# Mish as sigmoid, arctan and sine, in pairs of slices: moving the gate of an MLP from VectorE to ScalarE

**Trace summary.** One profiled execution on the slowest core, in us unless ns is written; L12 is line 12 of the kernel. 1 busy time (PEld: TensorE's weight loads), 2 busy tenths in 40 slices (PEclk: granted clock), 3 DMA queues, 4 the chain that ended last, 5 costly groups with the idle time before them and its releaser, 6 DMA issues.

```text
span 1092.9 us, 14137 instructions
## 1 busy us (share of the span) xinstructions
PE 1004.8 (92%) x4632; PEld 794.4 (73%) x4632; DVE 741.2 (68%) x1183; ACT 396.3 (36%) x690; POOL 448.1 (41%) x328
## 2 busy tenths in 40 slices
PE   7898899999988899898999877899999999999998
PEld 5676677777766676676677655688888888888887
DVE  7879999999999999999998999621121211213111
ACT  3143234333433333334334544432333332233322
POOL 6636544444444444434442445723323333332332
PEclk9998899999999989989999999999999999999999
DMA  7511011111111101101102021000000000000000
GB/s 282 202 59 40 5 44 44 43 43 46 44 60 47 48 19 66 48 16 60 67 1 87 16 72 58 1 1 1 29 0 29 0 22 7 0 29 0 29 1 29
DMA packets 9537, 46.22 MB, mean 42 GB/s; under 512 B 1184, under 2 KB 1312, under 8 KB 6432
## 3 DMA queue, kind: packets, MB, share of 16 engines
q1 hardware_dynamic: 9504, 45.82, 11.6%
HBM read 41.09 MB, written 4.72 MB: 42 GB/s over the span
## 4 chain that ended last, share of the span: by engine, by line
PE 56%; DVE 24%; issue 12%; ACT 4%; DMA 2%; POOL 1%; SPq 0%; DVEq 0%; POOLq 0%; ACTq 0%
PE acc L1036 16%; PE h L1022 9%; PE h L1024 9%; PE h L1023 9%; PE acc L1040 8%; DVE hidden L835 6%; DVE hidden L826 5%; DVE hidden L867 3%; DVE hidden L846 2%; DVE at_sb L791 2%; PE y_ps L1004 2%; ACT hidden L539 2%; DVE hidden L839 1%; PE a_ps L976 1%; DVE hidden L858 1%
## 5 line engine op out<-in xcount | busy, mean ns | idle before, releaser
L418 POOL TENSOR_TENSOR g_sb<-hidden,g_sb 128x512 fp32r<-128x512 f32 x192 | 265.2, 1381 | 618.8 <-ACT g_sb L522 611.2
L1036 PE MATMUL acc<-g_sb,w_sb 128*128 128x512 f32 x1152 | 310.6, 405 | 25.6 <-ACT g_sb L522 24.9
L1036 PEld LDWEIGHTS acc<-g_sb,w_sb 128*128 128x128 f32 x1152 | 212.5, 192 | 76.7 <-ACT g_sb L522 32.9
L874 DVE SCALAR_TENSOR_TENSOR hidden<-h,hidden 128x512 f32<-128x512 f32 x96 | 66.4, 692 | 294.9 <-ACT hidden L568 290.2
L1022 PE MATMUL h<-x_sb,w_sb 128*128 (+1 forms) x576 | 239.5, 416 | 0.2
L1024 PE MATMUL h<-x_sb,w_sb 128*128 (+1 forms) x576 | 232.2, 403 | 0.0
L1023 PE MATMUL h<-x_sb,w_sb 128*128 (+1 forms) x576 | 232.0, 403 | 0.0
L555 ACT ACTIVATE hidden<-hidden 128x512 f32<-128x512 f32 x96 | 60.7, 632 | 349.9 <-DVE hidden L839 349.9
L1040 PE MATMUL acc<-g_sb,w_sb 128*128 128x512 f32 x576 | 163.8, 392 | 0.6 <-POOL g_sb L418 0.4
L568 ACT ACTIVATE hidden<-h 128x512 f32<-128x512 f32 x96 | 57.4, 598 | 254.7 <-PE h L1024 254.7
L1024 PEld LDWEIGHTS h<-x_sb,w_sb 128*128 128x128 f32 x576 | 112.5, 195 | 25.1
(11 more groups left out here) (116 smaller groups left out, 1011.0 us busy)
## 6 DMA issues: line engine op xcount, KB each, us to landing
ring<-loads SPq DMA_DIRECT2D x22, 1152.0 KB, 5.1
x_sb<-weights SPq DMA_DIRECT2D x16, 384.0 KB, 6.1
ring<-weights SPq DMA_DIRECT2D x16, 384.0 KB, 3.0
out<-x_sb SPq DMA_DIRECT2D x5, 768.0 KB, 3.3
hidden<-loads SPq DMA_DIRECT2D x1, 1152.0 KB, 9.1
x_sb<-loads SPq DMA_DIRECT2D x1, 1152.0 KB, 11.2
out<-ring SPq DMA_DIRECT2D x3, 256.0 KB, 2.1
u_sb<-u_rows SPq DMA_DIRECT2D x1, 192.0 KB, 2.5
```

The costliest lines, as they stand in the source:

```text
L418: nc.gpsimd.tensor_tensor(g_sb[:, par, 1, :], q_sb[:, par, :], g_sb[:, par, 0, :].bitcast(F32), ALU.subtract).then_inc(g_rest, 1)
L1036: nc.tensor.matmul(acc[c][:, :], w_sb[:, part, f, DM + c * P:DM + (c + 1) * P], g_sb[:, i, 0, :], start=f == 0 and part == 0, stop=False)
```

**Timings so far.**

| what | value |
|---|---|
| time, median of 3 runs | 1094.98 us (1093.95 to 1095.83) |
| span of the profiled execution | 1092.9 us |
| TensorE busy | 1004.8 us (92%) |
| VectorE busy | 741.2 us (68%) |
| ScalarE busy | 396.3 us (36%) |
| GpSimd busy | 448.1 us (41%) |
| ScalarE, Exp of a slice from PSUM (L539) | mean 590 ns |
| ScalarE, Ln of a slice (L555) | mean 632 ns |
| ScalarE, rounding of a gated slice (L522) | mean 620 ns |
| VectorE passes of the gate | L826 1079, L867 1127, L835 999, L839 730, L858 692, L846 mean 764 (600 to 700 us) ns |
| 186 to 287 us: busy TensorE, VectorE, ScalarE; clock | 94.19, 98.64, 39.54 of 101 us; 0.94 |
| 590 to 690 us: the same | 78.98, 92.05, 50.42 of 100 us; 0.94 |
| 800 to 900 us: the same | 100.00, 21.69, 32.35 of 100 us; 1.00 |

**Reference program.**

```python
def _attn_ref(r, k, v, w, u):                 # (4, 8, 768, 48) each
    for t in range(S):
        kt, vt, rt = k[:, :, t], v[:, :, t], r[:, :, t]
        cur = einsum('bhd,bhe->bhde', u[None] * kt, vt)
        y[:, :, t] = einsum('bhd,bhde->bhe', rt, state + cur)
        state = w[None, :, :, None] * state + einsum('bhd,bhe->bhde', kt, vt)

def _moe_ref(x, w_in, w_out):                 # x (3072, 384), w_in (384, 2048), w_out (2048, 384)
    h = x @ w_in
    sp = np.where(h > 20.0, h, np.log1p(np.exp(np.minimum(h, 20.0))))
    return (h * np.tanh(sp)) @ w_out

def _moe2_ref(x, w_in, w_out):
    h = np.maximum(x @ w_in, 0.0)
    return h * h @ w_out
```

**Patch.** The gate is computed in another way: with s = sigmoid(h), tanh(softplus(h)) = (s / sqrt(2)) (sin(2 arctan(1 - s) + pi/4) + 1 / sqrt(2)), so that ScalarE does a sigmoid, an arctan and a sine for each slice and VectorE two passes. The sigmoid stands in another function table than arctan and sine, so ScalarE works on two slices at a time and loads each table once for a pair. The ups run three slices ahead of the downs, and the attention units four ahead of their tile's own. VectorE takes over from ScalarE: the rounding of x for tiles 1 to 5, the copying out of tiles 0 to 4, the rounding of the second MLP's weights and the rounding of the second MLP's x.

```diff
-AHEAD = 3
+AHEAD = 4
+LAG = 3
...
         def steps_of(j):
-            return [(s, j if s < FT - 2 else j + 1, (s + 2) % FT) for s in range(FT)]
+            return [(s, j if s < FT - LAG else j + 1, (s + LAG) % FT) for s in range(FT)]
...
+            def sigmoid(j, f):
                 t = FT * j + f
                 i = f % 2
                 act.wait_ge(up, t + 1)
                 if not (isinstance(t, int) and t < 2):
 
                     act.wait_ge(act_done, t - 1)
+                nc.scalar.activation(n_sb[:, i, :], h_ps[i][:, :], ACT.Sigmoid).then_inc(sigmoid_done, 1)
+
+            def angle(j, f):
...
+                act.wait_ge(h_used, t + 1)
+                nc.scalar.activation(n_sb[:, i, :], n_sb[:, i, :], ACT.Arctan, bias=1.0,
+                                     scale=-1.0).then_inc(angle_done, 1)
+
+            def sine(j, f):
...
+                act.wait_ge(angle_done, t + 1)
+                nc.scalar.activation(n_sb[:, i, :], n_sb[:, i, :], ACT.Sin, bias=QUARTER_PI,
+                                     scale=2.0).then_inc(sine_done, 1)
+
+            def mish_tile(j):
+                for f in range(0, FT, 2):
+                    nc.scalar.preload_act_table_set("sigmoid_and_others")
+                    sigmoid(j, f)
+                    sigmoid(j, f + 1)
+                    nc.scalar.preload_act_table_set("trig_and_small")
+                    angle(j, f)
+                    angle(j, f + 1)
+                    sine(j, f)
+                    sine(j, f + 1)
                     round_g(j, f)
+                    round_g(j, f + 1)
...
+            def scale_hidden(j, f):
                 t = FT * j + f
+                i = f % 2
+                dve.wait_ge(sigmoid_done, t + 1)
+                if not (isinstance(t, int) and t < 2):
+
+                    dve.wait_ge(g_rest, t - 1)
+                nc.vector.scalar_tensor_tensor(out=q_sb[:, i, :], in0=h_ps[i][:, :], scalar=ROOT_HALF,
+                                               in1=n_sb[:, i, :], op0=ALU.mult,
+                                               op1=ALU.mult).then_inc(h_used, 1)
+
+            def gate(j, f):
...
+                dve.wait_ge(h_used, t + 1)
+                dve.wait_ge(sine_done, t + 1)
+                nc.vector.scalar_tensor_tensor(out=q_sb[:, i, :], in0=n_sb[:, i, :], scalar=ROOT_HALF,
+                                               in1=q_sb[:, i, :], op0=ALU.add,
+                                               op1=ALU.mult).then_inc(act_done, 1)
...
+            def step(j, f, now=None, taken=None, passed=None):
                 if now:
                     mask_scores(*now)
+                if f % 2:
+                    scale_hidden(j, f)
                 if passed:
                     rest_x(*passed)
...
                 if now:
                     last = (now[0], now[1] - 1) if now[1] else (now[0] - 1, UNITS - 1)
                     if keeps_state(*last):
                         update_state(*last)
...
                     prepare_batch(*now)
                 if taken:
                     take_y(*taken)
...
+                if f % 2:
+                    gate(j, f - 1)
+                    gate(j, f)
+                else:
+                    scale_hidden(j, f)
+
+            def copy_out(j):
+                dve.wait_ge(w_rest_pool, FT - W1_DVE)
+                dve.wait_ge(down, FT * (j + 1))
+                for c in reversed(range(KT)):
+                    nc.vector.tensor_copy(x2_sb[:, at(j), c, :], acc[c][:, :].unsqueeze(1)).then_inc(acc_free, 1)
+
+            def round_weights2(f):
+                s = f % W2STAGE
+                dve.wait_ge(w2_in[s], 16 * (f // W2STAGE + 1))
+                dve.wait_ge(down, FT * (TILES - 1) + f + 1)
+                nc.vector.tensor_copy(w_sb[:, 0, f, :], w2_stage[:, s * WCOLS:(s + 1) * WCOLS]).then_inc(w_round, 1)
...
             def mlp1_tile(j):
                 for s, tile, f in steps_of(j):
...
+                    if kind_of(j, s) == MLP1:
+                        step(tile, f, *attention(j, s))
+                    else:
+                        square(tile, f)
+                    if last_tile(j) and 1 <= s <= KT:
+                        if s == 1:
+                            dve.wait_ge(up, FT * (TILES - 1))
+                        split_x2(TILES, s - 1, 0)
+                    if last_tile(j) and s >= 1:
+                        round_weights2(s - 1)
+                if last_tile(j):
+                    round_weights2(FT - 1)
+                else:
+                    copy_out(j)
```

More of the change, by code:

```diff
@@ L37 @@
 W1_EARLY = 9
-AHEAD = 3
+AHEAD = 4
+LAG = 3
 MLP1, MLP2 = 1, 2
-E_MAX = 8192.0
+ROOT_HALF = float(np.sqrt(0.5))
+QUARTER_PI = float(np.pi / 4)
 W_MIN, W_MAX = 0.7, 1.0
@@ L65, in build @@
         q_sb = hidden[:, 2:4, :]
-        p_sb = hidden[:, 4, :]
         ring = sb("ring", [P, 2, LCOLS])
@@ L163, in build @@
         up = sem("up")
-        e_done = sem("e_done")
-        e_cap = sem("e_cap")
+        sigmoid_done = sem("sigmoid_done")
         h_used = sem("h_used")
[L167 to L171, removed]
+        angle_done = sem("angle_done")
+        sine_done = sem("sine_done")
         relu = sem("relu")
@@ L250, in last_tile, with kind_of @@
             return isinstance(j, int) and j == TILES - 1
-        x2_split = {(TILES - 2, FT - 3): 0, (TILES - 2, FT - 2): 1, (TILES - 1, 1): 2}
-        def x2_part(j, s):
-            return x2_split.get((j, s)) if isinstance(j, int) else None
+        def kind_of(j, s):
+            return MLP2 if last_tile(j) and s >= FT - LAG else MLP1
         def keeps_state(j, u):
@@ L413, in rest_g, with rest_next @@
             def rest_g(j, f):
-                t = FT * j + f
-                par = (f + 1) % 2
-                pool.wait_ge(g_round, t)
+                n = FT * j + f
+                par = f % 2
+                pool.wait_ge(g_round, n + 1)
                 nc.gpsimd.tensor_tensor(g_sb[:, par, 1, :], q_sb[:, par, :], g_sb[:, par, 0, :].bitcast(F32),
                                         ALU.subtract).then_inc(g_rest, 1)
+            def rest_next(j, s):
+                if s < FT - 1:
+                    rest_g(j, s + 1)
+                else:
+                    rest_g(j + 1, 0)
             def batch(j, b):
@@ L453, in tile_steps @@
             def tile_steps(j):
-                for s, tile, f in steps_of(j):
-                    rest_g(tile, f)
+                for s in range(FT):
+                    rest_next(j, s)
                     now = attention(j, s)[0]
@@ L482, in _ @@
             batch(1, 1)
-            rest_g(0, 1)
+            batch_end(1, 1)
+            rest_g(0, 0)
             tile_steps(0)
@@ L490, in _, with split_weights, round_x @@
             with pool.Fori(TILES, 2 * TILES - 1) as j:
[L491 to L494, removed]
+                for s in range(FT):
+                    rest_next(j, s)
+            for s in range(FT - 1):
+                rest_next(2 * TILES - 1, s)
         @block.scalar
         def _(act):
[L499 to L506, removed]
+            def split_weights(f):
+                s = f % W1STAGE
+                act.wait_ge(w1_in[s], 16 * (f // W1STAGE + 1))
+                nc.scalar.activation(w_sb[:, 0, f, :], w1_stage[:, s * WCOLS:(s + 1) * WCOLS],
                                      ACT.Copy).then_inc(w_round, 1)
[L509 to L512, removed]
+            def round_x(b):
+                act.wait_ge(y_t, b + 1)
+                dst = x_tile(0, 0)[:, :, :, b * CHUNK:(b + 1) * CHUNK]
+                nc.scalar.activation(dst, y_parts(0, b).unsqueeze(1), ACT.Copy).then_inc(x_round, 1)
             def round_g(j, f):
                 t = FT * j + f
[L517 to L521, removed]
+                par = f % 2
+                act.wait_ge(act_done, t + 1)
+                if not (isinstance(t, int) and t < 2):
+                    act.wait_ge(down, t - 1)
                 nc.scalar.activation(g_sb[:, par, 0, :], q_sb[:, par, :], ACT.Copy).then_inc(g_round, 1)
@@ L573, in copy_last, with square_step @@
+            def square_step(j, f):
+                t = FT * j + f
+                i = f % 2
+                act.wait_ge(up, t + 1)
+                act.wait_ge(act_done, t - 1)
+                nc.scalar.activation(n_sb[:, i, :], h_ps[i][:, :], ACT.Relu).then_inc(relu, 1)
             def copy_last(dst):
@@ L594, in _ @@
                 for f in slices:
-                    split_weights(w1_stage, w1_in, f)
-                round_x(0, b)
+                    split_weights(f)
+                round_x(b)
             for f in range(12, FT):
-                split_weights(w1_stage, w1_in, f)
+                split_weights(f)
             act.sem_inc(acc_free, KT)
[L600 to L605, removed]
-                for s, tile, f in steps_of(j):
[L607 to L630, removed]
-                        continue
[L632 to L637, removed]
+            mish_tile(0)
```

(128 more changed lines are left out.)

73 lines of the change are left out of this document (6 added, 67 removed).

**Predicted.** VectorE was taken to bound the first MLP, with TensorE next in tiles with attention. From 1095 us, 53 (tiles 0 to 4) and 3 (sixth tile) came off and 3 (second MLP losses) went on: 1042 us, range 1021 to 1067.

**Outcome.** Run time went down by 6.5%.

The kernel takes 1023.54 us (1023.45 to 1023.87, 4 runs) against 1095.14 us before: a ratio of 0.935, with a 95% interval of 0.9337 to 0.9363. The profiled execution spans 1021.8 us, against 1092.9 us before.

What follows compares the result with a forecast made beforehand.

Steps and rivals of the forecast that it cites:

- ScalarE's load: First MLP, per pair of slices: two table loads and eight passes take ScalarE 7.5 us, against 11.2 us of TensorE.
- That TensorE would become the limit, and what it would give: Tiles with attention: TensorE becomes the bound, 5.61 us a slice; at most 18 us gained each, 12 counted for tiles 1-4.
- Tile 0: First tile of the first MLP: only 5 us gained, because the splitting of weights goes on there.
- the losses in the second MLP: Second MLP, fully busy at full clock, stays; small losses at its start and at tile ends cost 3 us.
- The sixth tile: First MLP's last tile: GpSimd's weight split between a pair's rests loops at about 11.3 us a pair; 3 us gained.
- The lead: First MLP: the third slice of lead gives a pair's chain of about 6 us about 11 us of time.
- The way to a slower end: First MLP: VectorE waits at the gate for sines, masks come late, 1.5 us lost per pair, 1110 us; slower given 0.05.

**Why the prediction was right, and its gain 18 us too small.**

**Main cause.** The kernel was bound by VectorE in the first MLP, and the change takes four of the gate's six VectorE passes a slice away. Taking two passes out of the old gate, with nothing else changed, brought the kernel from 1096.3 to 1002.0 us, and taking one out brought it to 1053.2 us. By tile with attention, with six, five and four VectorE passes in the old gate: 108.0, 100.1 and 91.7 us, with VectorE busy 105.6 of 108, 94.4 of 100 and 83.9 of 92 us. The last is TensorE's own time: it is busy all through. So the new gate had to get VectorE's load below the 92 us a tile that TensorE needs by itself (an estimate: with 83.9 us TensorE was full, with 94.4 us it wasn't yet). It got the load to 55.9 us.

Leaving out a pass also shortens the way from a slice's up to its down, but that wasn't the limit. Between 120 and 580 us of the kernel before, TensorE waited 35.0 us for masked scores and only 3.2 us for a gated slice; and with one more slice of lead and the old gate, which gives that way more time, the kernel took 1099.1 us, no less than before.

**ScalarE's load.** The prediction put a pair at 7.5 us of ScalarE, against 11.2 us of TensorE. ScalarE was busy 57.8 us in tile 2, which is 7.2 us a pair, and never the limit with attention.

**That TensorE would become the limit, and what it would give.** The prediction took the best slice of the old trace, 5.61 us, as the floor, saw at most 18 us a tile, and counted 12 us for each of tiles 1 to 4: 48 us. Measured: 13.0, 13.0, 14.7 and 8.6, in all 49.3 us. In tile 1, 7.1 us of that are TensorE's idle time and 5.9 us are its clock, which averaged 0.94 before and 1.00 after. A little of tile 4's 8.6 us is one attention unit that now runs earlier.

By the Trainium skill, page "SBUF — State Buffer", section "Who interferes with whom", a VectorE instruction with two inputs in SBUF contends with a GpSimd instruction that reads SBUF, and one of them stands still until the other is through. This case's trace agrees. Here are GpSimd's passes and some of VectorE's in the kernel before, from its timeline:

```profile
186.79 1.73 POOL L418 TENSOR_TENSOR g_sb<-hidden,g_sb 128x512 fp32r<-128x512 f32 x1 [3.41 <-ACT g_sb L522]
192.40 1.28 POOL L418 TENSOR_TENSOR g_sb<-hidden,g_sb 128x512 fp32r<-128x512 f32 x1 [3.88 <-ACT g_sb L522]
...
186.70 0.68 DVE L867 SCALAR_TENSOR_TENSOR hidden<-hidden 128x512 f32<-128x512 f32 x1
...
191.50 0.69 DVE L858 TENSOR_TENSOR hidden<-h,hidden 128x512 f32<-128x512 f32 x1
192.11 0.55 DVE L774 TENSOR_TENSOR y_sb<-y_ps,dv_sb 128x384 f32<-128x384 f32 x1
192.58 1.66 DVE L867 SCALAR_TENSOR_TENSOR hidden<-hidden 128x512 f32<-128x512 f32 x1
```

Both orders are there. At 186.70 us VectorE's pass (L867) starts 0.09 us before GpSimd's: it takes 0.68 us, and GpSimd's takes 1.73 us instead of 1.28. At 192.58 us the same pass of VectorE starts 0.18 us behind GpSimd's: now VectorE's takes 1.66 us and GpSimd's 1.28. So the six passes cost 5.3 us a slice (the means over the execution of 1127, 1079, 999, 730, 694 and 692 ns; 5.2 us in tile 1), not six times 0.68, which is 4.1 us. The two new ones cost 687 and 688 ns in the mean: the first reads one input from PSUM, and the second, with two inputs in SBUF, never took more than 694 ns; GpSimd makes the rest of a slice only after it. One of the old passes, the cap of the exponential (L826), has a single input, and it was stretched as well, to 1079 ns in the mean (0.41 us at the shortest); which rule holds for that one wasn't tested.

The stretched passes are also a part of why the old gate without two passes still kept VectorE busy 83.9 us: two of the passes that remained took 679 ns each in tile 2 before, and 854 and 925 ns there.

**Tile 0.** The prediction counted 5 us, on the ground that the splitting of the first MLP's weights goes on there. Measured: 16.1 us up to its end. This is the term that was mis-sized, and it makes 11 of the 18 us that the sum was short; the sixth tile makes 4.6 us, tiles 1 to 4 1.3 us and the losses in the second MLP, counted as 3 us and measured as 1.8, the rest. The 16.1 us are even too low a measure, since tile 0 of the kernel after ends with one more slice of ups and one more attention unit done. With the new gate and the old lead, where the tile's end holds the same work as before, it came at 163.7 us, 21.4 us earlier. The row of the kernel before for the later part of tile 0 (start and end, length, busy us of TensorE, its weight loads, VectorE, ScalarE and GpSimd, then the granted clock and DMA):

```profile
77.00:180.00 103.00, 92.47 (x439) 70.36 (x438) 101.44 (x159) 33.90 (x59) 53.65 (x35) 0.92 0.10 37
```

VectorE had been busy 101.4 of 103 us, as in tile 1 (105.6 of 108), at a clock of 0.92. So there was no reason to set tile 0 apart.

**The sixth tile.** The prediction said that GpSimd's split of the second MLP's weights would stand between the rests of a pair's two slices and wait for VectorE's rounding, and that this loop would take about 11.3 us a pair, worth 3 us of gain in all. The kernel after, timeline of one turn:

```profile
572.40 1.24 ACT L520 ACTIVATE g_sb<-hidden 128x512 fp32r<-128x512 f32 x2 [0.30 <-DVE hidden L815]
573.65 1.28 ACT L553 ACT_TABLE_LOAD   x1
574.95 1.08 ACT L535 ACTIVATE hidden<-h 128x512 f32<-128x512 f32 x2
575.36 1.26 POOL L414 TENSOR_TENSOR g_sb<-hidden,g_sb 128x512 fp32r<-128x512 f32 x1
...
576.73 0.69 DVE L806 SCALAR_TENSOR_TENSOR hidden<-h,hidden 128x512 f32<-128x512 f32 x1 [3.29 <-POOL g_sb L414]
...
577.34 0.55 DVE L858 CAST w_sb<-ring 128x768 fp32r<-128x768 f32 x1
578.03 1.82 POOL L407 TENSOR_TENSOR w_sb<-ring,w_sb 128x768 fp32r<-128x768 f32 x1 [1.41 <-DVE w_sb L858]
579.82 1.27 POOL L414 TENSOR_TENSOR g_sb<-hidden,g_sb 128x512 fp32r<-128x512 f32 x1
581.19 0.69 DVE L806 SCALAR_TENSOR_TENSOR hidden<-h,hidden 128x512 f32<-128x512 f32 x1 [3.30 <-POOL g_sb L414]
581.92 0.63 ACT L541 ACTIVATE hidden<-hidden 128x512 f32<-128x512 f32 x1 [3.83 <-DVE hidden L806]
...
585.15 1.28 ACT L553 ACT_TABLE_LOAD   x1
```

The rounding of the weights (L858) comes behind the scaling of the next pair's first slice; the split (L407) waits for it; the rest of the second slice (L414) waits for the split; the scaling of the next pair's second slice (L806) waits for that rest, and ScalarE's arctan (L541) for the scaling. A turn takes 585.15 - 573.65 = 11.50 us, against about 8.2 us that TensorE needs for two slices without attention (391.1 us for the 96 slices of the second MLP). That step was right in mechanism and size, and the tile gave 7.6 us, 4.6 more than counted: eight such turns would be 92 us, and the tile took 88.4. With GpSimd making both rests first and splitting the weights after them, the turn was 8.28 us, the tile 68.6 us and the kernel 999.6 us. So the loop costs the new kernel about 20 us in this tile, and the second MLP's stretch was 3.4 us shorter too.

**The lead.** The prediction held the third slice of lead for what gives the chain of a pair its time. That was wrong. With the new gate and the old lead of two the kernel took 1000.7 us, faster than with three; with the old gate and the lead of three it took 1099.1 us, 0.2% more than before. The lead has no part in the gain. With the lead of three, the weights' split falls in the bad place of the loop above: the sixth tile takes 88.4 us with it and 77.4 with the lead of two, 11 us of the 20.4 between the two profiled executions (23 between the medians). Another 5.3 us lie before the end of tile 0, most of it work that the lead of three does earlier (TensorE is busy 152.3 us up to there, against 148.4). Tiles 1 to 3 are 1.2 us shorter each with the lead of two; why wasn't tested. With the lead of three kept and only GpSimd's order changed the kernel took 999.6 us, so the lead of three need not cost anything.

**The way to a slower end.** It was that VectorE would sit at the gate until the sines are done, and masks would come late. Its sum doesn't come out: 1.5 us in each of 48 pairs are 72 us, which on top of the 1095 us of before make 1167 us, not 1110; from the forecast of 1042 they make 1114. In the kernel after, TensorE has no wait for a mask between 120 and 560 us. VectorE does wait for the sines (23.9 us between 120 and 560 us), but in time that it has to spare. The mechanism exists: with four VectorE passes on a scratch buffer put behind the new gate, masks came late in every tile up to tile 4 and the kernel took 1216.7 us.

**What was given back.** The old gate without two passes reached 1002.0 us, 21.6 us below the kernel after. Tile by tile, tiles 1 to 3 took 91.7 us against 95.1, and the sixth 82.3 against 88.4. Of the 3.4 us in a tile, 1.9 us are likely TensorE's wait for the split of x on VectorE, to which the change moved the rounding of x. That share is read from the trace; it wasn't tested by moving the rounding back.

**What to carry to other kernels.**

Before changing the form of a computation, take one pass out of the engine that you hold for the limit, even at the price of a wrong value, and time that: it tells in one run whether the engine's load is the limit, and how much load has to go before the next engine takes over. A pass's price is what it takes next to its neighbours, not alone, so count the passes by their means in the trace. And when a change moves work into another engine's queue, write down the order in that queue with the waits: a split that stood between two passes of a pair cost 20 us here in the sixth tile, and when it stood behind both, TensorE was busy 66 of the tile's 68 us.

**What the hardware showed.**

- Two functions of different table sets, in turn for each pair of slices, cost ScalarE 96 table loads of 1283 ns here, 123 us in all, and no more around them: a load started 0.01 us after the sigmoids' end (301.00 us) and the arctans 0.02 us after the load's (302.30 us). On an engine at 48% it cost the kernel nothing that the trace shows in the tiles with attention. By the Trainium skill, page "ScalarE: Activation LUTs", section "What ACT_TABLE_LOAD costs", each switch costs a load of about 1283 ns and a drain of about 1380 ns; the load agrees, the drain isn't seen in these stretches.
- Arctan, sine and sigmoid of 128x512 took 626, 615 and 598 ns in the mean, as the exponential (590) and the logarithm (632) before.
- Stopping TensorE for VectorE had a second price beside the waits: in tile 1 the change took away 7.1 us of idle time and 5.9 us of lower clock, in tile 2 9.4 and 3.6 us. After a stop of about 2.3 us the granted clock went from 1.00 to 0.53 for some 3 us. Without such stops the granted clock was 1.00 in all the tiles with attention.
- VectorE and GpSimd held each other up on passes of 128x512 with two inputs in SBUF: the one that started 0.1 to 0.2 us behind took 1.66 instead of 0.68 us (VectorE) or 1.73 instead of 1.28 us (GpSimd).
